# One score round of 24 matmuls in place of two half rounds, with a copy of the odd queries beside it

**Trace summary.** The page is one execution under the profiler, slowest core; times in us unless marked ns, Lnnn a source line. Parts: engine busy times, 40 slices in busy tenths (PEclk is TensorE's granted clock), DMA queues, the critical chain, the costliest instruction groups (busy, mean ns, idle before and its releaser), DMA issues.

```text
span 564.4 us, 21700 instructions
## 1 busy us (share of the span) xinstructions
PE 485.8 (86%) x9380; PEld 434.3 (77%) x9380; DVE 390.8 (69%) x637; ACT 228.4 (40%) x445; POOL 51.5 (9%) x98
## 2 busy tenths in 40 slices
PE   3678886768897976887978979999999999999996
PEld 2677776667786865786723459999999999999996
DVE  4767686677776776664453379977777787777873
ACT  1124443333433443435521266554454544544541
POOL 1202222211122222200000000000000000000000
PEclk9996678787767677757979989999999999999999
DMA  6433445544443444523899930010010000100101
GB/s 132 126 95 86 118 127 125 124 124 89 116 97 90 118 120 124 123 64 92 298 379 373 398 126 1 1 56 2 0 56 0 28 27 0 57 0 0 56 1 56
DMA packets 50051, 56.54 MB, mean 100 GB/s; under 512 B 28336, under 2 KB 41904, under 8 KB 49584
## 3 DMA queue, kind: packets, MB, share of 16 engines
q1 hardware_dynamic: 49968, 55.29, 33.5%
HBM read 50.56 MB, written 4.72 MB: 98 GB/s over the span
## 4 chain that ended last, share of the span: by engine, by line
PE 71%; issue 19%; DVE 5%; SPq 1%; POOL 1%; ACT 1%; DMA 1%; DVEq 0%; POOLq 0%
PE ps L365 15%; PE ps L648 12%; PE ps L649 12%; PE ps L650 12%; PE ps L631 4%; DVE QK L863 3%; PE ps L428 3%; PE ps L417 2%; PE ps L447 2%; PE ps L461 2%; PE ps L572 2%; PE ps L593 2%; PE ps L556 1%; POOL T L1228 1%; SPq L269 1%
## 5 line engine op out<-in xcount | busy, mean ns | idle before, releaser
L648 PE MATMUL ps<-whi,ghi 128*128 128x384 f32 x384 | 129.8, 338 | 2.2 <-DVE glo L1169 2.2
L649 PE MATMUL ps<-wlo,ghi 128*128 128x384 f32 x384 | 129.7, 338 | 0.0
L650 PE MATMUL ps<-whi,glo 128*128 128x384 f32 x384 | 128.8, 336 | 0.0
L365 PE MATMUL ps<-QK 48*64 48x64 f32 (+2 forms) x3840 | 97.1, 257 | 33.8 <-issue 21.7
L365 PEld LDWEIGHTS ps<-QK 48*64 48x64 f32 (+1 forms) x3840 | 85.3, 168 | 45.5 <-issue 25.2
L822 ACT ACTIVATE e_sb<-ps 128x512 f32<-128x512 f32 x96 | 57.5, 600 | 90.1 <-PE ps L631 90.1
L863 DVE TENSOR_TENSOR QK<-QK,T 128x768 f32<-128x768 f32 (+1 forms) x80 | 75.6, 950 | 24.9 <-PE ps L365 23.9
L649 PEld LDWEIGHTS ps<-wlo,ghi 128*128 128x128 f32 x384 | 72.6, 189 | 3.6
L648 PEld LDWEIGHTS ps<-whi,ghi 128*128 128x128 f32 x384 | 72.5, 189 | 3.6 <-issue 3.4
L650 PEld LDWEIGHTS ps<-whi,glo 128*128 128x128 f32 x384 | 72.7, 189 | 0.0
L1157 DVE SCALAR_TENSOR_TENSOR g_sb<-ps,e_sb 128x512 f32<-128x512 f32 x96 | 66.4, 692 | 3.3
(11 more groups left out here) (113 smaller groups left out, 525.9 us busy)
## 6 DMA issues: line engine op xcount, KB each, us to landing
w1a<-in_moe_w SPq DMA_DIRECT2D x16, 512.0 KB, 5.0
al<-in_alpha SPq DMA_DIRECT2D x32, 144.0 KB, 3.2
qr<-in_q SPq DMA_DIRECT2D x32, 144.0 KB, 3.6
kr<-in_k SPq DMA_DIRECT2D x32, 144.0 KB, 3.4
v_sb<-in_v SPq DMA_DIRECT2D x64, 72.0 KB
w2a<-in_moe_w SPq DMA_DIRECT2D x4, 1152.0 KB, 13.5
w2b<-in_moe_w SPq DMA_DIRECT2D x3, 1536.0 KB, 14.1
out_y<-o_sb SPq DMA_DIRECT2D x6, 768.0 KB, 3.5
```

Source lines behind the costliest of these rows:

```text
L365: mm = pe.matmul(ps[p * C:p * C + m, bank + h, x:x + n * HALF], keys[h * HB:h * HB + D, c * C:c * C + m], halves(queries, h, c, L, n)[:, : ...
L648: pe.matmul(ps[:, a, 0:DM], g_h, whi[:, f, :], start=(f == 0), stop=False)
L649: pe.matmul(ps[:, a, 0:DM], g_h, wlo[:, f, :], start=False, stop=False)
L650: mm = pe.matmul(ps[:, a, 0:DM], g_l, whi[:, f, :], start=False, stop=(f == FT - 1))
```

**Starting point.**

| what | value |
|---|---|
| median of three runs | 563.41 us |
| the profiled execution | 566.35 us, span 564.4 us |
| TensorE matmul busy | 485.8 us (86%) |
| VectorE busy | 390.8 us (69%) |
| ScalarE busy | 228.4 us (40%) |
| from 120 to 160 us: TensorE, VectorE, ScalarE busy of 40 us | 31.59, 30.20, 15.58 us |
| granted TensorE clock from 120 to 160 us, and from 300 to 564 us | 0.72, 0.99 |
| start of the first half of round 1 in two successive turns | 133.28 and 148.04 us |

**Task.**

```python
B, H, S, D = q.shape            # 4, 8, 768, 48
state = np.zeros((B, H, D, D), dtype=np.float32)
for t in range(S):
    state = alpha[:, :, t, :, None] * state + np.einsum('bhd,bhe->bhde', k[:, :, t], v[:, :, t])
    y[:, :, t] = np.einsum('bhd,bhde->bhe', q[:, :, t], state)
x = y.transpose(0, 2, 1, 3).reshape(B * S, H * D)
...                             # soft mixture: softmax of x @ phi, 8 experts with w1, w2
...                             # feed-forward: elu(x @ w_in) @ w_out
```

**Change tried.** The buffers `Q` and `K` of both parities now lie in one tile of five rows of 768, and the fifth, `q_raw`, takes a copy of the odd raw queries, made by ScalarE at the end of the turn before, in the order in which the scaled ones lie. One matmul for each chunk and head then takes 32 scaled and 32 raw columns of its own chunk, in place of two matmuls of 64. The two picks read their halves of the result. The load of the next keys waits for round 0 and the copy, no longer for the first half of round 1.

```diff
-        QK = [kq(f"QK{x}", [P, 2 * S]) for x in range(2)]
+        QK_all = kq("QK", [P, 5, S])
+        QK = [QK_all[:, 2 * x:2 * x + 2, :].rearrange("p w s -> p (w s)") for x in range(2)]
+        Q = [QK_all[:, 2 * x, :] for x in range(2)]
+        K = [QK_all[:, 2 * x + 1, :] for x in range(2)]
+        q_raw = QK_all[:, 4, :]
...
+        def pair_slot(bank, x):
+            return ps[:, bank:bank + 2, 0:2 * RW].rearrange("p h (c w n) -> p h c w n", c=CC, w=2)[:, :, :, x, :]
...
                 sp.wait_ge(k_odd, E + 1)
-                sp.wait_ge(r_early, 5 * E + 2)
+                sp.wait_ge(r_early, 4 * E + 1)
+                sp.wait_ge(q_odd, E + 1)
                 load_rows(kr, k, N, k_ld)
...
             def round1(i, par):
                 pe.wait_ge(k_first, i + 1)
                 pe.wait_ge(k_odd, i + 1)
+                pe.wait_ge(q_odd, i + 1)
+                pe.wait_ge(q_first, 2 * i + 2)
                 pe.wait_ge(p_early, 4 * i + 1)
-                score_round(R1A_AT, K[par], qr, 1, 1, r_early)
-                pe.wait_ge(q_first, 2 * i + 2)
-                score_round(R1B_AT, K[par], Q[par], 2, 1, r_early)
+                both = QK_all[:, 2 * par:5:4 - 2 * par, :]
+                for cp in range(CC):
+                    for p in range(2):
+                        for h in range(2):
+                            c = 2 * cp + p
+                            q2 = both[h * HB:h * HB + D, :, c * C:c * C + C].rearrange("d w (b two l) -> d w b two l", two=2, l=2)[:, :, :, 1, :]
+                            mm = pe.matmul(ps[p * C:p * C + C, R1_BANK + h, cp * C:cp * C + C],
+                                           K[par][h * HB:h * HB + D, c * C:c * C + C], q2, start=True, stop=True)
+                mm.then_inc(r_early, 1)
...
+            def odd_queries(i):
+                act.wait_ge(q_ld, 32 * i + 32)
+                later(act, r_early, 4 * i - 2)
+                dst = q_raw.rearrange("p (b two l) -> p b two l", two=2, l=2)[:, :, 1, :]
+                src = qr[:].rearrange("p (b l two) -> p b l two", l=2, two=2)[:, :, :, 1]
+                nc.scalar.copy(dst, src).then_inc(q_odd, 1)
...
                     last_scores(j, par)
                     states(j, par)
+                if has_n:
+                    odd_queries(j + 2)
...
             def pick1(i, par):
                 dve.wait_ge(p_early, 4 * i + 1)
-                dve.wait_ge(r_early, 5 * i + 3)
-                pick_and_clear(R1A_AT, 1, sc[par], 1, p_early)
+                dve.wait_ge(r_early, 4 * i + 2)
+                pick_and_clear(pair_slot(R1_BANK, 1), 1, sc[par], 1, p_early)
                 dve.wait_ge(p_early, 4 * i + 2)
-                pick(R1B_AT, 2, sc[par], 2, 1, p_early)
+                pick(pair_slot(R1_BANK, 0), 2, sc[par], 2, 1, p_early)
```

More of the change, by code:

```diff
@@ L46 @@
 RW = CC * HALF
-SLOT = 256
 NST = NC - 1
@@ L124, in build @@
         kq = Bump(KQ_OFF)
-        QK = [kq(f"QK{x}", [P, 2 * S]) for x in range(2)]
[L126 to L129, removed]
+        QK_all = kq("QK", [P, 5, S])
[3 more added lines that the diff above has]
+        q_raw = QK_all[:, 4, :]
+        LATE_OFF = KQ_OFF + 16 * S
+        att = Bump(kq.off)
         al = att("al", [P, S])
@@ L196, in build, with score_slot @@
         AUX = 4
[L198 to L203, removed]
+        def score_slot(bank):
+            return ps[:, bank:bank + 2, 0:RW].rearrange("p h (c n) -> p h c n", c=CC)
+        def pair_slot(bank, x):
+            return ps[:, bank:bank + 2, 0:2 * RW].rearrange("p h (c w n) -> p h c w n", c=CC, w=2)[:, :, :, x, :]
+        R0_BANK, R1_BANK, R2_BANK = 0, 0, 0
+        R3_BANK, R4_BANK, R5_BANK = 2, 2, 2
         KT_BANK, KV_BANK, Y_BANK = 4, 6, 4
@@ L212, in build @@
         totals = sem("totals")
-        k_odd, k_first, q_first = sem("k_odd"), sem("k_first"), sem("q_first")
+        k_odd, q_odd, k_first, q_first = sem("k_odd"), sem("q_odd"), sem("k_first"), sem("q_first")
         qk_early, qk_late = sem("qk_early"), sem("qk_late")
@@ L351, in halves, with score_round @@
                 return buf[h * HB:h * HB + D, c * C:c * C + chunks * C].rearrange("d (b two l) -> d b two l", two=2, l=L)
-            def score_round(at, keys, queries, L, odd, done, m=C, chunks=2):
-                bank, slot = at
+            def score_round(bank, keys, queries, L, odd, done, m=C, chunks=2):
                 for cp in range(CC):
@@ L363, in score_round @@
                             n = min(chunks, NC - c)
-                            x = slot * SLOT + cp * HALF
+                            x = cp * HALF
                             mm = pe.matmul(ps[p * C:p * C + m, bank + h, x:x + n * HALF],
@@ L374, in round0 @@
                 later(pe, p_early, 4 * i)
-                score_round(R0_AT, kr, qr, 1, 0, r_early)
+                score_round(R0_BANK, kr, qr, 1, 0, r_early)
             def round1(i, par):
@@ L389, in round2 @@
                 pe.wait_ge(p_early, 4 * i + 3)
-                score_round(R2_AT, K[par], Q[par], 4, 1, r_early)
+                score_round(R2_BANK, K[par], Q[par], 4, 1, r_early)
             def round3(i, par):
@@ L395, in round3 @@
                 later(pe, p_last, 2 * i)
-                score_round(R3_AT, K[par], Q[par], 8, 1, r_early)
+                score_round(R3_BANK, K[par], Q[par], 8, 1, r_early)
             def round4(i, par):
@@ L401, in round4 @@
                 pe.wait_ge(p_late, 2 * i + 1)
-                score_round(R4_AT, K[par], Q[par], 16, 1, r_late)
+                score_round(R4_BANK, K[par], Q[par], 16, 1, r_late)
             def round5(i, par):
@@ L407, in round5 @@
                 pe.wait_ge(p_late, 2 * i + 2)
-                score_round(R5_AT, K[par], Q[par], 32, 1, r_late, HALF, 1)
+                score_round(R5_BANK, K[par], Q[par], 32, 1, r_late, HALF, 1)
             def keys_back(i, par):
@@ L716, in last_scores @@
                     r = slice(p * C, p * C + HALF)
-                    nc.scalar.copy(sc[par][r, :, :, HALF:C], score_slot(*R5_AT)[r]).then_inc(p_last, 1)
+                    nc.scalar.copy(sc[par][r, :, :, HALF:C], score_slot(R5_BANK)[r]).then_inc(p_last, 1)
             def states(i, par):
@@ L731, in states, with body @@
                                    ps[0:CH, KV_BANK + p, 0:n * D].rearrange("p (c e) -> p c e", c=n)).then_inc(kv_ev, 1)
-            def body(j, par, has_p=True, has_l=True, has_e=True):
+            def body(j, par, has_p=True, has_l=True, has_e=True, has_n=True):
                 if has_e:
@@ L742, in body @@
                     states(j, par)
+                if has_n:
+                    odd_queries(j + 2)
             act.wait_ge(setup_pool, 1)
+            odd_queries(0)
             body(-1, 1, has_p=False, has_l=False)
@@ L750, in _ @@
                 body(2 * m + 3, 1)
-            body(NP - 2, 0)
-            body(NP - 1, 1, has_e=False)
+            body(NP - 2, 0, has_n=False)
+            body(NP - 1, 1, has_e=False, has_n=False)
             def x_back(m):
@@ L875, in block_scale, with pick, pick_and_clear @@
                 return mul(split(dst, L)[:, :, x, :], split(src, L)[:, :, x, :], t.unsqueeze(2).to_broadcast([P, S // (2 * L), L]))
-            def pick(at, n, sc_, L, odd, done):
+            def pick(data, n, sc_, L, odd, done):
                 dst = sc_[:].rearrange("p h c (b two l) -> p (h c) b two l", two=2, l=L)[:, :, :, odd, :]
-                data = score_slot(*at)
                 m = mask_sb[:, n * HALF:n * HALF + HALF].rearrange("p (b l) -> p b l", l=L).unsqueeze(1).to_broadcast([P, NC, HALF // L, L])
                 nc.vector.copy_predicated(dst, m, data).then_inc(done, 1)
-            def pick_and_clear(at, n, sc_, odd, done):
+            def pick_and_clear(data, n, sc_, odd, done):
                 dst = sc_[:].rearrange("p h c (b two) -> p (h c) b two", two=2)[:, :, :, odd].bitcast(I32)
-                data = score_slot(*at).bitcast(I32)
+                data = data.bitcast(I32)
                 m = mask_sb[:, n * HALF:n * HALF + HALF].unsqueeze(1).to_broadcast([P, NC, HALF])
@@ L929, in diagonal @@
                 later(dve, intra_mm, i - 1)
-                dve.wait_ge(r_early, 5 * i + 1)
-                pick_and_clear(R0_AT, 0, sc[par], 0, p_early)
+                dve.wait_ge(r_early, 4 * i + 1)
+                pick_and_clear(score_slot(R0_BANK), 0, sc[par], 0, p_early)
             def pick1(i, par):
                 dve.wait_ge(p_early, 4 * i + 1)
-                dve.wait_ge(r_early, 5 * i + 3)
-                pick_and_clear(R1A_AT, 1, sc[par], 1, p_early)
+                dve.wait_ge(r_early, 4 * i + 2)
+                pick_and_clear(pair_slot(R1_BANK, 1), 1, sc[par], 1, p_early)
                 dve.wait_ge(p_early, 4 * i + 2)
-                pick(R1B_AT, 2, sc[par], 2, 1, p_early)
+                pick(pair_slot(R1_BANK, 0), 2, sc[par], 2, 1, p_early)
             def level2(i, par):
@@ L954, in level3 @@
                 dve.wait_ge(qk_early, 2 * i + 1)
```

(12 more changed lines are left out.)

**Outcome.** The edit saved 2.8% of the run time.

The kernel now takes 548.33 us, the median of four runs (545.73 to 550.27), against 563.78 us of four runs of the kernel before (559.82 to 566.32). The ratio is 0.9724, with a 95% interval of 0.9675 to 0.9773: 15.45 us or 2.7% less. The profiled execution has a span of 543.8 us, against 564.4 us; it was the fastest of the four after and the slowest before, so the two traces lie further apart (20.6 us) than the medians.

A forecast was written before the change was run, and what follows sets the result against it. The prediction took the attention turns as a ping-pong mostly set by TensorE, VectorE close behind. About 12 us saved on round 1, plus 1 us for gaps, less 2 us for VectorE, gave 552.5 us, between 545 and 559.5 us.

The forecast's parts named there:

- The time and the direction: Whole kernel: 552.5 us; faster by over 1% with chance 0.76, within 1% with 0.19, slower by over 1% with 0.05.
- The price of the half round: Round 1 in sixteen attention turns: removing one half's 0.9 us of matmuls saves about 0.75 us a turn, 12 us.
- The gaps: TensorE's "issue" gaps in the turns: fewer instructions may shorten them a little, counted as 1 us saved.
- The first pick: VectorE's first pick after round 1: may start earlier, having waited 16.8 us in 12 turns, 1.4 us a turn.
- VectorE as the next limit: Behind the first pick in the turns: VectorE becomes the limit, taking 2 us off the gain.
- The copy on ScalarE: One added ScalarE copy, ahead of that of the odd keys: 0.56 us, costing nothing on the chain.
- The clock as the way to the other side: TensorE in the turns: lower clock granted longer, 0.4 us for each of two rounds, some 6 us, 569 us; slower: 0.05.

**Why the prediction held, and which of its terms did not.**

The main cause: the change takes 24 matmuls, 96 instructions, out of each of sixteen unrolled turns, and TensorE there is held up by the arrival of its own code: in the old kernel all 29 of its "issue" gaps from 40 to 250 us stand at the edge of a block of 256 instructions and end 1.29 to 1.67 us after a transfer of 256 instructions has landed. Transfers of instructions fell from 69 to 63, a turn from 15.69 to 14.53 us, the time from 563.78 to 548.33 us. With 23 of the matmuls left out of the old kernel and nothing else changed, it took 546.5 us; with 24 spare matmuls added to the new one, 562.89 us. With the 24 remaining matmuls made twice as wide, so that round 1 took 1.59 us in place of 0.94 us without an instruction more, it took 548.1 us, at a somewhat higher granted clock (0.77 in place of 0.72 from 40 to 250 us): array time put back cost nothing that can be seen, instructions put back cost it all.

- **The time and the direction.** 552.5 us was forecast, between 545 and 559.5 us, and 548.33 us measured: inside the range, with the gain 15.45 us where 11 us was forecast.
- **The price of the half round.** The prediction took the 0.9 us of one half of round 1 as work on the chain, 0.75 us a turn after losses, 12 us in all. That the time fell into the range was luck in so far: the mechanism was the wrong one. TensorE was the engine that set the turn, but not by the length of its matmuls. With the remaining matmuls twice as wide, round 1 took 34.7 in place of 19.1 us over the 16 turns, and the time stayed.
- **The gaps.** This is the term that was mis-sized: 1 us in all was counted for shorter "issue" gaps. They make up 23.6% of the chain in the old kernel from 120 to 160 us, and they stand where a block of 256 instructions ends. The starts of two transfers lie 3.3 us or more apart, 4.2 us in the median of either kernel. A turn lost 96 instructions, 0.375 of a block, which at 4.2 us makes 1.6 us by this estimate; 1.16 us was measured. TensorE was kept waiting at 29 of some 50 blocks in the old kernel and at 27 of 47 in the new one, so that only a part of the blocks sets the time. The Trainium skill, "Advanced Engine Details and Errata", section "ISA Cache", gives a cache line of 16 KB, 256 instructions; this trace agrees, with transfers of 16,384 bytes and gaps a multiple of 256 instructions apart.
- **The first pick.** It was forecast to come earlier. It did: its wait for round 1 fell from 16.8 to 3.1 us. But the wait moved, to 18.5 us at the first scaling of the queries, behind their load. Such a sum of waits was no gain in itself, nor was the new one a loss of its size: with the loads in another order it vanished, the turn stayed at 14.52 us, and the time was 544.57 us, with an interval that overlaps that of the change.
- **VectorE as the next limit.** 2 us were taken off for it. No run shows such a loss; VectorE went from 69% to 71% of the span and still waited.
- **The copy on ScalarE.** Forecast to cost nothing: right. It takes 0.56 us a turn, ends two microseconds before it is needed, and with the old number of matmuls beside it the kernel stood at 0.9984 of the old time (0.9936 to 1.0033).
- **The clock as the way to the other side.** It didn't come. From 120 to 160 us the granted clock was 0.72 before and 0.78 after, from 160 to 200 us 0.72 and 0.69, and from 40 to 250 us 0.72 in both. Nor did the clock set the turn: with spare matmuls of 8 columns it was 0.65 and with those of 64 columns 0.71, and the turns took 15.52 and 15.58 us. The 6 us of that step do not follow from its own terms either: 0.4 us for two rounds in 16 turns is 12.8 us.

What stays open: why the starts of two transfers lie some 4 us apart when one lands in about 1 us, and why TensorE goes on only 1.1 to 1.7 us after the landing. That the transfers wait behind data is borne out, not proved: with the expert weights loaded early the late turns took 13.77 us in place of 14.40 us and the gaps 13.4 in place of 22.1 us from 100 to 240 us. A TensorE program with the turns in a hardware loop wasn't tried.

**What to carry to other kernels.**

Where a long unrolled stretch of small matmuls has idle time named "issue", count the instructions between the gaps, and hold the ends of the gaps against the landings of the transfers of instructions. If the counts are multiples of one number (256 here) and each gap ends behind a landing, code arrives too slowly, and a change is to be priced by what it takes out of the instruction count as well as by the array's time. Here matmuls of twice the width cost nothing that could be seen, and merging two narrow ones paid although it needed a copy on an engine that had time. A sum of waits on an engine beside the limit, like 16.8 us for the first pick or 18.5 us for the queries, is not a price: take it away and see whether the turn moves.
